# State tokens in split products, double-buffered x loads, late weight tiles split by ACT and DVE, and the last output product moved behind the second layer's first

### What is the reference?

```python
# x (8, 8, 512, 64), state (8, 8, 32, 64): batch, head, tokens, head width
scores = scale * x @ state.T           # softmax over 32 states  -> a
xread  = a @ state                     # 512 tokens per head
scores2 = scale * state @ x.T          # softmax over 512 tokens -> a2
sread  = a2 @ x                        # 32 state tokens per head
t = concat([xread, sread], axis=2)     # -> 8 * 544 = 4352 rows of 512
# first layer: w_a, w_b (512, 1536), w_out1 (1536, 512)
t = (t @ w_a) * (t @ w_b) @ w_out1
# second layer: w_in2 (512, 2048), w_out2 (2048, 512)
h = t @ w_in2
out = (h - tanh(h)) @ w_out2
```

### What does the change do?

- The staging tile of x is doubled, x comes in four pieces of a batch instead of two, and the state loads move from SP's queue to ACT's. The loads of the first layer's weights are spread differently: two of six pairs of w_a and w_b and two of six pieces of the output weights are loaded in batches 2 to 5, two more pairs near the loop's end, and the rest in block 0.
- Block 0's hidden products become split products: ACT rounds and DVE subtracts each pair of weight tiles (128x1024) into a ring of three, two steps ahead, and the state reads are split as they are evacuated.
- The second layer's last six weight tiles are split by ACT and DVE in its first block, in place of POOL.
- The last output product of block 8 comes behind the second layer's first hidden product, which no longer waits for the last elementwise product.
- The last eight stores are issued half by SP and half by ACT.

```diff
+    LATE = EARLY + NCH
             def load_x(i):
-                for q in range(2):
-                    if i > 0:
-                        sp.wait_ge(x_ready, 2 * (i - 1) + q + 1)
-                    sp.dma_start(x_stage[:, 4 * q:4 * q + 4, :, :].rearrange("p h c d -> p h (c d)"),
-                                 x_v[i, :, 4 * q:4 * q + 4, :]).then_inc(x_loaded[q], 16)
+                for u in range(KC):
+                    if i > 1:
+                        sp.wait_ge(x_ready, KC * (i - 2) + u + 1)
+                    sp.dma_start(x_stage[i % 2][:, 2 * u:2 * u + 2, :, :].rearrange("p h c d -> p h (c d)"),
+                                 x_v[i, :, 2 * u:2 * u + 2, :]).then_inc(x_loaded[i % 2][u], 16)
...
             for i in range(1, B + 1):
                 if i + 2 < B:
                     load_x(i + 2)
-                if i <= NCH:
-                    load_wab(i - 1)
-                if 2 <= i < NCH:
-                    load_wo(i)
+                if i in (2, 4):
+                    load_wab(i // 2 - 1)
+                if i in (3, 5):
+                    load_wo((i - 3) // 2)
                 if i > 1:
                     store_at(i - 2)
-            store_at(B - 1)
+                if i in (7, 8):
+                    load_wab(i - 5)
+            for c in range(2, NCH):
+                load_wo(c)
+                if c + 2 < NCH:
+                    load_wab(c + 2)
+                if c == 2:
+                    store_at(B - 1)
...
             def hidden(idx, f, which, n):
                 if idx == 0:
-                    c, cols = f // 2, slice((f % 2) * P, (f % 2 + 1) * P)
                     for u in range(KC):
-                        mm = pe.matmul(hid[which][:, 0:n], wab[:, c, u, which, cols], x1[:, u, :], start=u == 0, stop=u == KC - 1)
+                        mm = split_product(pe, hid[which][:, 0:n], (wch[f % 3][:, u, which, :], wcl[f % 3][:, u, which, :]),
+                                           (x1h[:, u, :], x1l[:, u, :]), u == 0, u == KC - 1)
...
-                output(idx, F1 - 1, n)
+                if idx < NB:
+                    output(idx, F1 - 1, n)
...
-                    pe.wait_ge(v_ready, f + 1)
+                    if f < LATE:
+                        pe.wait_ge(v_ready, f + 1)
+                    else:
+                        pe.wait_ge(late_ready, f + 1 - LATE)
                     if isinstance(blk, int) and blk == 0:
                         pe.wait_ge(a_copied, F1 * (NB + 1))
-                        pe.wait_ge(ab_done, F1 * (NB + 1))
+                        if f == 1:
+                            pe.wait_ge(ab_done, F1 * (NB + 1))
...
                     if f < F2:
                         hidden2(f)
+                    if isinstance(blk, int) and blk == 0 and f == 0:
+
+                        output(NB, F1 - 1, BLK)
...
+            def round_w(f):
+                c, cols = f // 2, slice((f % 2) * P, (f % 2 + 1) * P)
+                act.wait_ge(wab_loaded[c], 32)
+                if f < 3:
+
+                    act.wait_ge(sread_mm, 2 * B)
+                    act.wait_ge(x_ready, KC * B)
+                else:
+                    act.wait_ge(b_mm, f - 2)
+                act.copy(wch[f % 3][:, :, :, :], wab[:, c, :, :, cols]).then_inc(wc_high, 1)
+            def round_late(k):
+                f = LATE + k
+
+                act.wait_ge(y1_mm, F1 * NB + 2 * k + 2)
+                act.wait_ge(v_loaded[f % 2], 32 * (f // 2 + 1))
+                act.copy(w2o[:, k, 0, :], stage[:, f % 2, :]).then_inc(late_high, 1)
...
-                    if idx == NB and f >= F1 - 2:
-                        x2_remainder(2 * (f - F1 + 2))
-                        x2_remainder(2 * (f - F1 + 2) + 1)
+                    if idx == NB and f == F1 - 2:
+                        for c in range(KC):
+                            x2_remainder(c)
```

More of the change, by code:

```diff
@@ L75, in build @@
         stt_mm, stt_copied = sem("stt_mm"), sem("stt_copied")
-        x_loaded, x_ready = [sem(f"x_loaded_{q}") for q in range(2)], sem("x_ready")
+        x_loaded, x_ready = [[sem(f"x_loaded_{r}_{u}") for u in range(KC)] for r in range(2)], sem("x_ready")
         wab_loaded = [sem(f"wab_loaded_{c}") for c in range(NCH)]
@@ L84, in build @@
         a2t_copied, at_dve, at_act = sem("a2t_copied"), sem("at_dve"), sem("at_act")
-        sread_mm, reads_scaled, read_mm, x1_copied = sem("sread_mm"), sem("reads_scaled"), sem("read_mm"), sem("x1_copied")
+        sread_mm, reads_scaled, read_mm, x1_high, x1_low = sem("sread_mm"), sem("reads_scaled"), sem("read_mm"), sem("x1_high"), sem("x1_low")
         at_stored = [sem(f"at_stored_{r}") for r in range(2)]
@@ L89, in build @@
         wo_high, wo_ready = sem("wo_high"), sem("wo_ready")
+        wc_high, wc_low = sem("wc_high"), sem("wc_low")
         at_loaded, at_high, at_low = sem("at_loaded"), sem("at_high"), sem("at_low")
@@ L97, in build @@
         v_high, v_ready = sem("v_high"), sem("v_ready")
+        late_high, late_ready = sem("late_high"), sem("late_ready")
         x2_loaded, x2_high, x2_low = sem("x2_loaded"), sem("x2_high"), sem("x2_low")
@@ L129, in build @@
         first = ExitStack()
+        x_stage1 = sb(first, "x_stage1", [P, H, QC, D])
+        first.close()
+        first = ExitStack()
         swh, swl = [None, None], [None, None]
@@ L140, in build @@
         attn = ExitStack()
-        x_stage = sb(attn, "x_stage", [P, H, QC, D])
-        x_sb2 = sb(attn, "x_sb2", [P, QC, H, D])
-        x_sb = [sb(attn, f"x_sb{r}", [P, QC, H, D]) for r in range(2)] + [x_sb2]
+        x_sb2, x_sb0 = sb(attn, "x_sb2", [P, QC, H, D]), sb(attn, "x_sb0", [P, QC, H, D])
+        x_stage = [sb(attn, "x_stage0", [P, H, QC, D]), x_stage1]
+        x_sb = [x_sb0, sb(attn, "x_sb1", [P, QC, H, D]), x_sb2]
         xt = sb(attn, "xt", [P, KC, S])
@@ L153, in build @@
         at[1] = sb(attn, "at1", [P, 2, S])
-        x1 = sb(attn, "x1", [P, KC, TAIL])
+        x1h = sb(attn, "x1h", [P, KC, TAIL], F32R)
+        x1l = sb(attn, "x1l", [P, KC, TAIL], F32R)
         reads = sb(attn, "reads", [P, 2, D])
@@ L165, in build @@
         pad = sb(mlp1, "mlp1_pad", [P, BLK + BLK // 2])
+        split = ExitStack()
+        wch, wcl = [None] * 3, [None] * 3
+        for r in range(3):
+            wch[r] = sb(split, f"wch{r}", [P, KC, 2, P], F32R)
+            wcl[r] = sb(split, f"wcl{r}", [P, KC, 2, P], F32R)
+        split.close()
         y1 = sb(mlp1, "y1", [P, KC, BLK])
-        at_raw = sb(mlp1, "at_raw", [P, 2, S])
         ath = sb(mlp1, "ath", [P, 2, S], F32R)
         atl = sb(mlp1, "atl", [P, 2, S], F32R)
+        x_raw = sb(mlp1, "x_raw", [P, KC, BLK])
+        at_raw = sb(mlp1, "at_raw", [P, 2, S])
         mlp1.close()
@@ L176, in build @@
         third = [sb(outer, f"third{r}", [P, BLK]) for r in range(2)]
+        pad2 = sb(outer, "x_raw_place", [P, KC, BLK])
         tanh = [sb(outer, f"tanh{r}", [P, BLK]) for r in range(2)]
-        x_raw = sb(outer, "x_raw", [P, KC, BLK])
         xh = sb(outer, "xh", [P, KC, BLK], F32R)
@@ L249, in load_wo @@
                              wo1_v[:, 2 * k:2 * k + 2, :]).then_inc(wo_loaded[k % 2], 16)
-            for b in range(4):
-                load_state(b)
             load_x(0)
-            for b in range(4, 8):
-                load_state(b)
             load_x(1)
             load_x(2)
-            load_wo(0)
-            load_wo(1)
             for i in range(1, B + 1):
@@ L288, in load_w2 @@
                     sp.wait_ge(wo_ready, F1 // 2)
+                elif f - 2 < LATE:
+                    sp.wait_ge(v_ready, f - 1)
                 else:
-                    sp.wait_ge(v_ready, f - 1)
+                    sp.wait_ge(late_ready, f - 1 - LATE)
                 v = stage[:, f % 2, :]
@@ L312, in _ @@
                     load_x2(0, BLK)
-            for f in range(6, F2 - 2):
+            for f in range(6, LATE + 2):
                 load_w2(f)
             store_y1(NB)
-            load_w2(F2 - 2)
-            load_w2(F2 - 1)
+            for f in range(LATE + 2, F2):
+                load_w2(f)
             sp.wait_ge(y1_stored, 16 * (NB + 1))
@@ L331, in _ @@
             sp.wait_ge(y2_act, NB * 2 + 1)
-            sp.wait_ge(y2_dve, NB * 2 + 1)
-            for b in range(B):
+            for b in range(B // 2):
                 sp.dma_start(out_v[b, S:T, :], y2[(b % 4) * NS:(b % 4 + 1) * NS, b // 4, :]).then_inc(y2_stored, 16)
@@ L344, in unstage @@
             def unstage(i):
-                for q in range(2):
-                    pool.wait_ge(x_loaded[q], 16 * (i + 1))
+                for u in range(KC):
+                    pool.wait_ge(x_loaded[i % 2][u], 16 * (i // 2 + 1))
                     if i > 2:
                         pool.wait_ge(sread_mm, 2 * (i - 2))
-                    hs = slice(4 * q, 4 * q + 4)
+                    hs = slice(2 * u, 2 * u + 2)
                     pool.tensor_copy(x_sb[i % 3][:, :, hs, :].rearrange("p c h d -> p h c d"),
```

(69 more changed lines are left out.)

### Where does the old version spend its time?

How to read it: one execution, slowest core, us unless ns; L and a number is a source line. 1 busy time by engine, 2 the same in 40 slices (tenths; PEclk the granted TensorE clock), 3 DMA queues, 4 the chain that set the end, 5 groups by cost and what they waited for, 6 DMA issues and landing times.

```text
span 1507.3 us, 20042 instructions
## 1 busy us (share of the span) xinstructions
PE 1455.5 (97%) x7744; PEld 1162.2 (77%) x7744; DVE 765.9 (51%) x1247; ACT 578.0 (38%) x1098; POOL 110.6 (7%) x74
## 2 busy tenths in 40 slices
PE   6679999999999999999999999999999999999997
PEld 4569777777777777777778888888888888888886
DVE  4661333333333333343565656666565666656565
ACT  6541323233333333333234434444444444444443
POOL 3540000000101000013420000000000000000000
PEclk9989999999999999999999999999999999999999
DMA  7630001010202020111210101001010100101000
GB/s 238 216 138 25 29 0 43 1 42 1 71 1 70 1 70 21 50 35 50 89 51 1 56 1 56 0 0 56 0 56 0 56 0 12 44 0 42 0 28 15
DMA packets 36608, 62.75 MB, mean 42 GB/s; under 512 B 4032, under 2 KB 27584, under 8 KB 33472
## 3 DMA queue, kind: packets, MB, share of 16 engines
q1 hardware_dynamic: 36544, 61.87, 12.3%
HBM read 39.85 MB, written 22.02 MB: 41 GB/s over the span
## 4 chain that ended last, share of the span: by engine, by line
PE 92%; DVE 3%; DMA 2%; ACT 1%; POOL 1%; issue 1%; SPq 0%; DVEq 0%; ACTq 0%; POOLq 0%
PE bank L25 29%; PE bank L27 28%; PE bank L26 28%; PE bank L488 3%; PE bank L523 3%; DMA x_stage<-in_x_dram 2%; PE bank L412 0%; POOL wo L365 0%; DMA sn<-in_state_dram 0%; DMA at_d<-at 0%; DVE neg L910 0%; DVE a L794 0%; ACT a L650 0%; DVE max L792 0%; DVE g L912 0%
## 5 line engine op out<-in xcount | busy, mean ns | idle before, releaser
L742 ACT CAST gh<-g 128x512 fp32r<-128x512 f32 (+1 forms) x144 | 85.9, 597 | 322.2 <-DVE g L912 322.2
L865 DVE TENSOR_TENSOR ab<-ab,bank 128x512 f32<-128x512 f32 (+1 forms) x108 | 71.0, 658 | 233.5 <-PE bank L27 193.6
L902 DVE SCALAR_TENSOR_TENSOR neg<-third,h 128x512 f32<-128x512 f32 (+1 forms) x144 | 95.4, 662 | 155.9 <-ACT third L747 155.9
L25 PE MATMUL bank<-abh,wo 128*128 128x512 f32 (+1 forms) x432 | 165.3, 383 | 3.5 <-DVE abl L867 3.4
L26 PE MATMUL bank<-abl,wo 128*128 128x512 f32 (+1 forms) x432 | 163.1, 377 | 0.0
L27 PE MATMUL bank<-abh,wo 128*128 128x512 f32 (+1 forms) x432 | 163.0, 377 | 0.0
L25 PE MATMUL bank<-ath,swh 128*128 128x512 f32 x384 | 155.5, 405 | 0.0
L27 PE MATMUL bank<-ath,swl 128*128 128x512 f32 x384 | 150.3, 391 | 0.0
L26 PE MATMUL bank<-atl,swh 128*128 128x512 f32 x384 | 149.4, 389 | 0.0
L896 DVE TENSOR_TENSOR gl<-g,gh 128x512 fp32r<-128x512 f32 (+1 forms) x144 | 96.8, 672 | 95.4 <-ACT gh L742 95.4
L714 ACT CAST abh<-ab 128x512 fp32r<-128x512 f32 (+1 forms) x108 | 64.4, 596 | 175.3 <-DVE ab L865 175.3
(11 more groups left out here) (108 smaller groups left out, 2909.8 us busy)
## 6 DMA issues: line engine op xcount, KB each, us to landing
x_stage<-in_x_dram SPq DMA_DIRECT2D x16, 512.0 KB, 5.8
x_d<-y SPq DMA_DIRECT2D x8, 1024.0 KB, 5.1
x_raw<-x_d SPq DMA_DIRECT2D x8, 1024.0 KB, 6.3
out_dram<-y SPq DMA_DIRECT2D x8, 1024.0 KB, 4.5
at_d<-at SPq DMA_DIRECT2D x8, 512.0 KB, 5.0
at_raw<-at_d SPq DMA_DIRECT2D x8, 512.0 KB, 5.7
stage<-in_moe_w_in_dram SPq DMA_DIRECT2D x16, 256.0 KB, 5.6
stage<-in_moe_w_out_dram SPq DMA_DIRECT2D x16, 256.0 KB, 5.5
```

What stands on the lines that cost most here:

```text
L25: pe.matmul(out, w_hi, m_hi, start=first, stop=False)
L742: act.copy(gh[(f - 1) % 3][:, 0:n], g[(f - 1) % 2][:, 0:n]).then_inc(g_high, 1)
L865: dve.tensor_tensor(ab[:, 0:n], ab[:, 0:n], hid[1][:, 0:n], ALU.mult).then_inc(ab_done, 1)
L902: dve.scalar_tensor_tensor(out=neg[s][:, 0:n], in0=third[s][:, 0:n], scalar=1.0, in1=h[s][:, 0:n], op0=ALU.subtract, op1=ALU.mult).then_in ...
```

### How fast was the old version?

| | |
|---|---|
| profiled execution: time, span | 1509.1 us, 1507.3 us |
| PE busy | 1455.5 us (97%), 7744 matmuls |
| DVE busy | 765.9 us (51%) |
| ACT busy | 578.0 us (38%) |
| POOL busy | 110.6 us (7%) |
| DMA, first three of 40 slices | 238, 216, 138 GB/s |
| chain that ended last | PE 92%, DVE 3%, DMA 2% |

### What was predicted before the run?

The prediction took TensorE to bound the kernel from block 0 on, with gains where it doesn't or its work shrinks: 12 + 6 + 6 + 2 = 26 us off 1506.7, so 1480.7; it predicted 1480.5 us, range 1472 to 1492.

### Faster or slower?

Run time went down by 1.6%.

The kernel after takes 1483.24 us (median of four, 1481.74 to 1484.50) against 1507.39 us for the kernel before beside it (1504.94 to 1510.66): a ratio of 0.9838, 95% interval [0.9817, 0.9860], or 24.2 us less.

What follows compares the result with a forecast made beforehand.

Steps and rivals of the forecast that it cites:

- attention: Attention loop: second staging tile and about 4 MB of weights leaving the loop save 12 us, of 15.5 at the early pace.
- block 0: First block: split hidden products save 7.2 us in twelve steps, about 1 us is added before the first; counted 6 us.
- the switch between the layers: Between the layers: moved output product covers the last elementwise chain, DVE no longer beside POOL's late splits; 6 us, some clock.
- the end: After the last copy: 6.1 us pass, mostly eight stores issued in turn; two queues save about 2 us.
- the DMA links of the chain: Attention loop: transfers of x as links of the chain, the first of 8.66 us, at 11.05 us a batch.
- the pace of the first batches: Attention loop: first two batches' state reads end 8.47 us apart; all six later batches at that pace would save 15.5 us.
- The step's price: Block 0: a step's 24 new hidden matmuls take 2.86 us against 3.46, 0.6 us less, 7.2 us in twelve steps.
- The part ahead of the first step: Block 0: splitting weights on ACT and DVE adds about 1 us before the first step.
- The strongest way to no gain: Attention stays at 11 us a batch through DVE and POOL; new splits stall both layers' first blocks; then about 1504 us.

### Why was the prediction right, and which of its terms were not?

The forecast was 1480.5 us with a range of 1472 to 1492; 1483.24 us was measured. Its sum was 26 us, from attention 12, block 0 6, the switch between the layers 6, the end 2; the measured stages are 12.0, 3.0, 9.1 and 1.8, which make 25.9 us of span (24.2 us by the medians). That the sum fits to 0.1 us is luck: block 0 gave 3.0 us less than was counted, and the switch 3.1 us more.

**The main cause of the gain, attention: size right, mechanism wrong.** The forecast gave the 12 us to the second staging tile of x and to lighter traffic. What held the loop at 11 us a batch was a circle through an in-order list: SP's next x load stood behind a load of output weights that waited for POOL to split an earlier piece out of the same half of their staging tile (38.0 us of waiting in four waits), and POOL's split stood behind the rearranging of the x that had just come. With the four late pieces of output weights moved behind the loop and nothing else changed in the kernel before, the last state reads began at 84.76 us in place of 98.83, and the kernel took 1495.78 us against 1505.54. With them put back into the loop of the kernel after, which has two staging tiles, the last state reads began at 98.71 us and the kernel took 1493.35 us. The second tile and the fewer w_a and w_b loads are worth some 1 us of the loop (62.3 us without them, 61.3 with, in one trace of each). With the new order of the first loads the first state reads come later, at 25.46 us in place of 24.03. The wait was in the trace of before, in the list of SP's own waits and in the chain; the forecast took the DMA links of the chain and not what released them. Its 12 us came from the pace of the first batches, 8.5 us each, which any cure of the loop would have brought back, so the right size says nothing for the mechanism. The Trainium skill, "DMA: Bandwidth & Descriptors", section "Anatomy of one DMA — SWDGE (gpsimd) path", says that DMA engines don't wait on semaphores and that every such wait happens on the issuing sequencer before dispatch; the trace agrees, with 38.0 us of it on SP.

**The switch between the layers: 9.1 us in place of 6, and from one part only.** The forecast named the moved output product and the end of POOL's late splits. With the output product moved back the kernel took 1482.82 us, the same as after; with POOL's late splits back it took 1490.78 us. The kernel before shows how, in VectorE's operations at the switch, TensorE's two waits, and the 20 us of the second wait (clock third from the end):

```profile
732.59 0.69 DVE L865 TENSOR_TENSOR ab<-ab,bank 128x512 f32<-128x512 f32 x1 [3.32 <-PE bank L27]
733.97 1.65 DVE L867 TENSOR_TENSOR abl<-ab,abh 128x512 fp32r<-128x512 f32 x1 [0.69 <-ACT abh L714]
...
741.14 2.82 DVE L867 TENSOR_TENSOR abl<-ab,abh 128x512 fp32r<-128x512 f32 x1 [0.68 <-ACT abh L714]
...
762.20 2.07 DVE L896 TENSOR_TENSOR gl<-g,gh 128x512 fp32r<-128x512 f32 x1 [0.69 <-ACT gh L742]
```

```profile
744.02 0.51 PE L25 MATMUL bank<-abh,wo 128*128 128x512 f32 x1 [3.38 <-DVE abl L867]
...
764.33 0.80 PE L25 MATMUL bank<-w2e,gh 128*128 128x512 f32 x1 [3.43 <-DVE gl L896]
```

```profile
760.00:780.00 20.00, 16.57 (x62) 13.17 (x62) 13.68 (x20) 8.57 (x16) 3.64 (x2) 0.83 0.01 1
```

After, one wait is left:

```profile
737.42 0.47 PE L25 MATMUL bank<-w2e,gh 128*128 128x512 f32 x1 [0.64 <-DVE gl L973]
```

Beside POOL, a VectorE subtraction of two SBUF tiles took 1.57 to 2.82 us in place of 0.69, and the four remainders of x, in the kernel with POOL's late splits back, 8.56 us in place of 2.49, while a product with one input in PSUM stayed at 0.69 us. TensorE waited for them twice in the kernel before (3.38 and 3.43 us), and in the 20 us of the second wait its granted clock averaged 0.83, which means a part of them at the lower of its two levels, 1.2 GHz in place of 2.4; after, the idle time of the whole switch is 0.64 us and the clock 1.00. So the idle time fell by 6.2 us, which is the 6 of the forecast; the other 2.9 us go with the clock, which had cost some 3.4 us ((1 - 0.83) x 20) and which the forecast named but hardly counted. The Trainium skill, "SBUF — State Buffer", section "Who interferes with whom", says that a DVE instruction with two SBUF inputs contends with a GpSimd instruction that reads SBUF, and one with at most one SBUF input outside the 2-port modes doesn't; the traces agree (1.57 to 2.82 us against 0.69).

**Block 0: 3.0 us in place of 6.** The step's price was right: 36 matmuls follow each other at 0.12 us, 4.32 us, against 4.89 before, which is 6.8 us in twelve steps. The part ahead of the first step was put at 1 us and cost 1.4 us: the first product waits for the rounding of the weights (1.06 us), their remainder (1.62 us) and that of the state reads (0.28 us), 4.38 us behind the state reads in place of 2.93. Not foreseen at all was the clock. After 2.0 us of idle time TensorE's first 4.43 us of block 0 ran at a mean granted clock of 0.62, that is at 1.2 GHz for the most part, where matmuls came every 0.21 us in place of 0.12; (1 - 0.62) x 4.43 = 1.7 us. Another 0.3 us was TensorE's wait for a remainder that took 2.01 us in place of 0.43 beside POOL's split of the output weights. What is left over, some 0.4 us, is not assigned.

That the clock took a good part of the missing gain is borne out by two other kernels with the same split products, the one with POOL's late splits back and the one with the output weights back in the loop. Their block 0 began after the same 2.0 us of idle time but kept a granted clock of 1.00 in its first 4.4 us, and took 60.5 and 60.3 us in place of 62.7: 5.2 and 5.4 us less than before, near the forecast's 6. So the wait and the split products, even together, don't have to bring the clock down. In these two the clock had already been low in the last 8 us of the loop (0.79 and 0.57, against 1.00 in the kernel after); with plain products put back into the kernel after it was 1.00 both there and in block 0, which began after 0.56 us of idle time. What decides it stays open.

**The end: 1.8 us in place of 2.** From the start of the last copy to the end of the span 4.53 us pass in place of 6.11, with the eight stores on two queues. No run put the stores back alone, but the stage took 12.9 to 13.2 us in the three kernels traced with all eight on SP and 11.3 to 11.5 us in the five with four on each.

**The strongest way to no gain** that the forecast named, the loop held at 11 us by DVE and POOL and the new splits as expensive as the rest is cheap, had POOL in it rightly, but as a waiting partner and not as a busy one: POOL is busy for 110.6 us of the whole span before. The stages show no stall from the new splits beyond block 0's first steps.

Two edits on the kernel before, the output weights behind the loop and the late tiles on ACT and DVE, give 1486.26 us: 23.2 of the 25.9 us of span. The plain products in block 0 cost 2.9 us of span when put back. Of the rest, the stores on two queues go with 1.8 us at the end, and the second staging tile, the spread w_a and w_b loads and the moved output product are worth 1 us or nothing.

### What carries over to other kernels?

An engine that issues loads in order passes every wait on to all that stand behind: before a deeper buffer or lighter traffic is bought for a late transfer, look at which wait of the issuing engine stands ahead of it in the chain, and move the issue that waits out of the way. A helper engine with little to do can still sit in a circle (load, rearrange, split, free the staging tile, load), and then its few microseconds count in every round. And in this kernel splitting work on POOL cost nothing only where TensorE wasn't waiting for a VectorE operation that ran beside it, above all one on two SBUF tiles.

### What did the runs show of the hardware that was not expected?

- POOL's split of a 128x1024 tile and VectorE's operations on two SBUF tiles slow each other: the remainder of a 128x512 tile went from 0.69 us to as much as 2.82 us, and POOL's own subtraction from 2.40 to 2.72 us. A comparison with a single SBUF input (128x512, result uint8) took 1.26 us in place of 0.42 beside POOL, so an operation with one SBUF input isn't safe by that alone.
- The granted clock at the border between the sparse loop and dense work differed between kernels with the same matmuls and the same 2.0 us of idle time there: a mean of 0.62 in the next 4.43 us of the kernel after, 1.00 in the two kernels where it had been low (0.79 and 0.57) in the 8 us ahead.
